# Reading the accumulators ahead of the gate, and other orders of the weights, y and masks, in a fused attention and MLP kernel

### Which function is being tuned?

```python
for t in range(S):
    state = alpha[:, :, t, :, None] * state + np.einsum('bhd,bhe->bhde', k[:, :, t], v[:, :, t])
    y[:, :, t] = np.einsum('bhd,bhde->bhe', q[:, :, t], state)
# x: [3072 tokens, 384]
h = x @ w_in              # [3072, 2048]
sp = np.where(h > 20.0, h, np.log1p(np.exp(np.minimum(h, 20.0))))
x = (h * np.tanh(sp)) @ w_out
h = np.maximum(x @ w_in2, 0.0)
out = h * h @ w_out2
```

### What does the change do?

- ACT runs `read_acc` ahead of the gate of iteration 3, and PE waits for the copy of each accumulator alone, not for all three.
- `y` has two buffers, and each 64-row half is announced and moved by itself.
- The weight stage has seven parts of two slices in place of three parts of four. Loads in the opening come in another order: both `move_y(0)` and `move_y(1)` are issued before `load_chunk(2)`.
- A chunk begins one iteration sooner (`4 * s - 6`); its step `x` comes at the same iteration as before, now last in it. In DVE's iteration the mask comes first of the chunk's steps. The splits of the weights are one iteration later in most places.

```diff
--- before.py
+++ after.py
@@ -29,14 +29,14 @@
 TILE = 4 * P
 WARM_UP = 14
 LAG = 3
-HSLOT, GSLOT, STAGES = 3, 4, 3
-WCH = 4
+HSLOT, GSLOT, STAGES = 3, 4, 7
+WCH = 8
 MPC = MT // WCH
 Q = 16
 MOVES = 4
 IT2 = N1 * MT
 LAST = (N1 + N2) * MT
-X_AT = 7
+X_AT = 8
 
 
 def tile_of(s):
@@ -45,7 +45,7 @@
 
 def begins(s):
 
-    return 4 * s - 5
+    return 4 * s - 6
 
 
 BEGUN = {begins(s): s for s in range(2, CHUNKS)}
...
-        y = sb("y", [P, W])
+        y = sb("y", [P, 2, W])
...
@@ -203,13 +204,15 @@
             def move_y(s):
 
 
-                sp.wait_ge(y_ready, s + 1)
                 wait(sp, xlo_ready, s - 1)
                 for half in range(2):
+                    sp.wait_ge(y_ready, 2 * s + half + 1)
                     rows = slice(half * HP, half * HP + HD)
-                    sp.dma_start(x_new[half * HD:(half + 1) * HD, s % 2, :, :], y[rows, 0:KD * P]).then_inc(y_moved, Q)
+                    sp.dma_start(x_new[half * HD:(half + 1) * HD, s % 2, :, :],
+                                 y[rows, s % 2, 0:KD * P]).then_inc(y_moved[s % 2], Q)
                     to = 2 * HD + half * HD // 3
-                    sp.dma_start(x_new[to:to + HD // 3, s % 2, :, :], y[rows, KD * P:W]).then_inc(y_moved, Q)
+                    sp.dma_start(x_new[to:to + HD // 3, s % 2, :, :],
+                                 y[rows, s % 2, KD * P:W]).then_inc(y_moved[s % 2], Q)
 
             def load_weights(use, c):
                 j = use * WCH + c
@@ -244,26 +247,32 @@
             for s in range(2):
                 load_chunk(s)
                 load_values(s)
-            load_weights(0, 0)
-            load_weights(0, 1)
+            for c in range(4):
+                load_weights(0, c)
+            move_y(0)
+            load_weights(0, 4)
+            load_weights(0, 5)
+            move_y(1)
             load_chunk(2)
             load_values(2)
-            load_weights(0, 2)
-            move_y(0)
-            load_chunk(3)
-            move_y(1)
-            load_values(3)
-            load_weights(0, 3)
             load_weights(1, 0)
             load_weights(1, 1)
+            load_weights(0, 6)
+            load_chunk(3)
+            load_values(3)
+            load_weights(1, 2)
+            load_weights(0, 7)
+            load_weights(1, 3)
             load_chunk(4)
             move_y(2)
             load_values(4)
-            load_weights(1, 2)
+            load_weights(1, 4)
+            load_weights(1, 5)
             load_chunk(5)
             move_y(3)
             load_values(5)
-            load_weights(1, 3)
+            load_weights(1, 6)
+            load_weights(1, 7)
             for s in range(6, CHUNKS + 2):
                 if s < CHUNKS:
                     load_chunk(s)
@@ -302,7 +311,7 @@
             def att_scores(s):
                 room = room_of(s)
                 pe.wait_ge(qq_ready, s + 1)
-                wait(pe, y_ready, before(s))
+                wait(pe, y_ready, 2 * before(s))
                 for p in range(PAIRS):
                     for row, bank in ((0, room.a), (HP, room.b)):
                         last = pe.matmul(bank[:, p, :], room.kk[row:row + HD, p, :],
@@ -361,11 +370,11 @@
                 if n in (0, N1):
                     pe.wait_ge(wlo_ready[1], n // N1 * MT + m + 1)
                 pe.wait_ge(glo_ready, it + 1)
-                if m == 0:
-                    wait(pe, res_ready, n * KD)
                 wide = slice(0, width(it))
                 gh, gl = g_hi[:, it % GSLOT, wide], g_lo[:, it % GSLOT, wide]
                 for c in range(KD):
+                    if m == 0 and n > 0:
+                        pe.wait_ge(res_ready, (n - 1) * KD + c + 1)
                     cols = slice(c * P, (c + 1) * P)
                     parts = ((wout_hi[:, m, cols], gh), (wout_hi[:, m, cols], gl), (wout_lo[:, m, cols], gh))
                     for i, (a, b) in enumerate(parts):
@@ -414,14 +423,15 @@
                 act.activation(kk_tok[:, :, :], room_of(s).t, ACT.Copy).then_inc(kktok_ready, 1)
 
             def att_y(s):
-                room = room_of(s)
+                room, slot = room_of(s), s % 2
                 act.wait_ge(y_done, s + 1)
-                wait(act, y_moved, s * MOVES * Q)
-                act.activation(room.pairs(y[0:HD, :]), room.a[0:HD, :, :], ACT.Copy)
-                act.activation(room.pairs(y[HP:HP + HD, :]), room.b[HP:HP + HD, :, :], ACT.Copy).then_inc(y_ready, 1)
+                wait(act, y_moved[slot], s // 2 * MOVES * Q)
+                for row, bank in ((0, room.a), (HP, room.b)):
+                    act.activation(room.pairs(y[row:row + HD, slot, :]), bank[row:row + HD, :, :],
+                                   ACT.Copy).then_inc(y_ready, 1)
 
             def att_x(s):
-                act.wait_ge(y_moved, (s + 1) * MOVES * Q)
+                act.wait_ge(y_moved[s % 2], (s // 2 + 1) * MOVES * Q)
                 wait(act, up_done, tiles_to_ring(s) * MT)
                 act.activation(x_hi[:, :, s % RING * P:(s % RING + 1) * P], x_new[:, s % 2, :, :],
                                ACT.Copy).then_inc(xhi_ready, 1)
@@ -460,42 +470,40 @@
             act.wait_ge(const_set, 3)
             att_kk_tok(0)
             att_y(0)
-            for m in range(MPC):
+            for m in range(4):
                 split_weights(0, m)
             att_kk_tok(1)
-            for m in range(MPC, 2 * MPC):
+            for m in range(4, 8):
                 split_weights(0, m)
             att_y(1)
             att_x(0)
-            for m in range(2 * MPC, 3 * MPC):
+            for m in range(8, 12):
                 split_weights(0, m)
             att_x(1)
             for it in range(LAST):
                 n, m = divmod(it, MT)
+                if m == LAG and n > 0:
+                    read_acc(n - 1)
                 if n < N1:
                     gate(it)
                 else:
                     read_h(it)
                 if it > IT2:
                     split_g(it - 1)
-                if m == LAG and n > 0:
-                    read_acc(n - 1)
-                if (s := chunk_at(it, X_AT)) is not None:
-                    att_x(s)
                 if (s := chunk_at(it, 3)) is not None:
                     att_kk_tok(s)
                 if (s := chunk_at(it, 4)) is not None:
                     att_y(s)
-                if it < MPC:
-                    split_weights(0, 3 * MPC + it)
-                if n == 0:
-                    split_weights(1, m)
-                if n == N1 - 1 and m > 0:
-                    split_weights(2, m - 1)
-                if it == IT2:
-                    split_weights(2, MT - 1)
-                if n == N1:
-                    split_weights(3, m)
+                if 2 <= it < 6:
+                    split_weights(0, 10 + it)
+                if 0 < it <= MT:
+                    split_weights(1, it - 1)
+                if IT2 - MT < it <= IT2:
+                    split_weights(2, (it - 1) % MT)
+                if IT2 < it <= IT2 + MT:
+                    split_weights(3, (it - 1) % MT)
+                if (s := chunk_at(it, X_AT)) is not None:
+                    att_x(s)
             split_g(LAST - 1)
             read_acc(N1 + N2 - 1)
 
@@ -613,8 +621,8 @@
                     square(it)
                 if it > 0:
                     split_g(it - 1)
-                if (s := chunk_at(it, X_AT)) is not None:
-                    att_x(s)
+                if (s := chunk_at(it, 3)) is not None:
+                    att_mask(s)
                 if (s := chunk_at(it, 5)) is not None:
                     att_state(s)
                 if (s := chunk_at(it, 0)) is not None:
@@ -623,20 +631,18 @@
                     att_scale(s)
                 if (s := chunk_at(it, 2)) is not None:
                     att_keep(s)
-                if (s := chunk_at(it, 3)) is not None:
-                    att_mask(s)
-                if it < 2 * MPC:
-                    split_weights(0, 2 * MPC + it)
-                if n == 0:
-                    split_weights(1, m)
-                if n == N1 - 1 and m > 0:
-                    split_weights(2, m - 1)
-                if it == IT2:
-                    split_weights(2, MT - 1)
-                if n == N1:
-                    split_weights(3, m)
+                if it < 8:
+                    split_weights(0, 8 + it)
+                if 0 < it <= MT:
+                    split_weights(1, it - 1)
+                if IT2 - MT < it <= IT2:
+                    split_weights(2, (it - 1) % MT)
+                if IT2 < it <= IT2 + MT:
+                    split_weights(3, (it - 1) % MT)
                 if (s := chunk_at(it, 0)) is not None:
                     att_decay(s)
+                if (s := chunk_at(it, X_AT)) is not None:
+                    att_x(s)
                 if N1 - 1 <= n < N1 + N2 - 1 and m in (6, 8, 10):
                     split_mid(n - N1 + 1, (m - 6) // 2)
             split_g(LAST - 1)
```

(3 more changed lines are left out.)

### What does the profiler show before the change?

How to read it: one execution, slowest core, us unless ns; L and a number is a source line. 1 busy time by engine, 2 the same in 40 slices (tenths; PEclk the granted TensorE clock), 3 DMA queues, 4 the chain that set the end, 5 groups by cost and what they waited for, 6 DMA issues and landing times.

```text
span 950.5 us, 13193 instructions
## 1 busy us (share of the span) xinstructions
PE 903.0 (95%) x5340; PEld 755.9 (80%) x5340; DVE 382.6 (40%) x669; ACT 310.8 (33%) x616; POOL 2.1 (0%) x11
## 2 busy tenths in 40 slices
PE   5888999999999999999989999899899899899898
PEld 5788988888888888888878788788788788788786
DVE  6655563344443344432223345333233243243222
ACT  4434333334233333332333433322322222222222
POOL 0000000000000000000000000000000000000000
PEclk9889999999999999999999999999999999999999
DMA  8422423110320311121132130010100100000000
GB/s 273 143 94 91 151 68 101 51 50 30 113 85 24 117 50 51 46 63 39 70 133 67 34 100 0 27 41 1 66 1 1 67 1 1 33 1 1 34 0 34
DMA packets 30988, 55.96 MB, mean 59 GB/s; under 512 B 3664, under 2 KB 16208, under 8 KB 30928
## 3 DMA queue, kind: packets, MB, share of 16 engines
q1 hardware_dynamic: 30928, 55.13, 17.8%
HBM read 40.96 MB, written 9.44 MB: 53 GB/s over the span
## 4 chain that ended last, share of the span: by engine, by line
PE 88%; ACT 3%; DMA 3%; issue 2%; DVE 2%; SPq 1%; ACTq 0%; DVEq 0%
PE acc_ps L372 40%; PE up_ps L354 13%; PE up_ps L356 13%; PE up_ps L355 13%; DMA stage<-w_out 2%; PE bank_a L308 2%; PE bank_a L331 2%; ACT res L457 2%; PE bank_a L325 2%; PE bank_t L313 1%; PE bank_t L339 1%; DVE score L549 1%; DMA x_new<-y 0%; SPq L212 0%; ACT g_hi L436 0%
## 5 line engine op out<-in xcount | busy, mean ns | idle before, releaser
L372 PE MATMUL acc_ps<-g_hi,wout_hi 128*128 128x512 f32 (+1 forms) x624 | 236.0, 378 | 20.1 <-ACT res L457 20.1
L354 PE MATMUL up_ps<-x_hi,win_hi 128*128 128x512 f32 (+1 forms) x624 | 236.2, 379 | 9.3 <-DVE x_lo L560 7.9
L355 PE MATMUL up_ps<-x_lo,win_hi 128*128 128x512 f32 (+1 forms) x624 | 233.6, 374 | 0.0
L356 PE MATMUL up_ps<-x_hi,win_lo 128*128 128x512 f32 (+1 forms) x624 | 233.5, 374 | 0.0
L372 PE MATMUL acc_ps<-g_hi,wout_lo 128*128 128x512 f32 (+1 forms) x624 | 233.0, 373 | 0.0
L372 PE MATMUL acc_ps<-g_lo,wout_hi 128*128 128x512 f32 (+1 forms) x624 | 233.0, 373 | 0.0
L572 DVE TENSOR_TENSOR g_lo<-h,g_hi 128x512 fp32r<-128x512 f32 (+1 forms) x208 | 133.7, 643 | 104.8 <-ACT g_hi L436 104.7
L566 DVE TENSOR_TENSOR h<-h 128x512 f32<-128x512 f32 x96 | 66.4, 692 | 260.5 <-ACT h L441 260.5
L434 ACT ACTIVATE h<-up_ps 128x512 f32<-128x512 f32 (+1 forms) x112 | 60.1, 537 | 285.6 <-PE up_ps L356 285.6
L372 PEld LDWEIGHTS acc_ps<-g_hi,wout_hi 128*128 128x128 f32 x624 | 117.8, 189 | 44.1 <-DVE g_lo L572 15.8
L441 ACT ACTIVATE h<-up_ps 128x512 f32<-128x512 f32 x96 | 57.4, 598 | 287.0 <-PE up_ps L356 287.0
(11 more groups left out here) (72 smaller groups left out, 576.7 us busy)
## 6 DMA issues: line engine op xcount, KB each, us to landing
att_in<-alpha SPq DMA_DIRECT2D x24, 258.5 KB, 3.0
att_in<-k SPq DMA_DIRECT2D x24, 256.0 KB, 4.0
att_in<-q SPq DMA_DIRECT2D x24, 256.0 KB, 4.2
stage<-w_in SPq DMA_DIRECT2D x8, 768.0 KB, 6.5
stage<-w_out SPq DMA_DIRECT2D x8, 768.0 KB, 4.9
att_in<-v SPq DMA_DIRECT2D x24, 192.0 KB, 2.6
att_in<-mid_dram SPq DMA_DIRECT2D x6, 768.0 KB, 6.0
mid_dram<-res SPq DMA_DIRECT2D x5, 768.0 KB, 5.2
```

The lines of the kernel that those rows point to most:

```text
L354: pe.matmul(bank, win_hi[:, c, w], x_hi[:, c, cols], start=(c == 0), stop=False)
L355: pe.matmul(bank, win_hi[:, c, w], x_lo[:, c, cols], start=False, stop=False)
L356: last = pe.matmul(bank, win_lo[:, c, w], x_hi[:, c, cols], start=False, stop=(c == KD - 1))
L372: last = pe.matmul(acc_ps[c][:, wide], a, b, start=(m == 0 and i == 0), stop=(m == MT - 1 and i == 2))
```

### How long did it take before?

| what | before |
|---|---|
| median of 3 runs | 957.54 us (956.13 to 958.26) |
| the profiled execution, its own time | 952.22 us |
| its span in the trace | 950.5 us |
| PE busy | 903.0 us (95%) |
| DVE busy | 382.6 us (40%) |
| ACT busy | 310.8 us (33%) |
| mean granted clock | 0.99 |

### What was predicted before the run?

The prediction took TensorE to bound the kernel, busy for 903 of 950.5 us. From 957.5 us it took 19.5 us for the accumulator copies and 6 us for the opening, giving 932 us, range 925 to 941 us.

### What happened to the run time?

Faster: a run takes 4.3% less time than it did.

| what | before | after |
|---|---|---|
| median, in the same comparison | 956.84 us (952.53 to 958.26, 4 runs) | 914.53 us (914.06 to 915.23, 4 runs) |
| the profiled execution, its own time | 952.22 us | 914.41 us |
| its span in the trace | 950.5 us | 912.7 us |
| PE busy | 903.0 us (95%) | 896.7 us (98%) |
| PE idle (span less busy) | 47.5 us | 16.0 us |

The ratio is 0.9566, with a 95% interval of 0.9534 to 0.9598. The forecast was 932 us with a range of 925 to 941 us: the direction was right, the gain much too small.

The account below looks back on a forecast made before the run.

Parts of the forecast that it names:

- The tile ends: Where `down` waits for copies out of the accumulators: copying ahead of iteration 3's gate was to save 19 to 20 us.
- 9 x 0.374 = 3.4 us for nine matmuls: At tile ends, PE's remaining `up` matmuls before it needs the accumulators, time enough for three ACT writes of 1.9 us.
- The further slack of waiting for each accumulator alone: At tile ends, PE's separate wait for each copy was to give extra slack; no size was given.
- the 6 us for the opening: At the kernel's start, the total saving expected from sooner x, masks first and smaller weight parts: 6 us.
- The first term: In the opening, two `y` buffers and moves no longer queued behind loads were to bring x some 4 us sooner.
- The second term: Between 20 and 80 us, masks first and smaller weight parts loaded ahead were to return 2 to 3 us of idle time.
- counted nothing for the clock: In the opening, the clock was 0.74 and 0.83 in two windows; no gain was included for it.
- Masks first in DVE's iteration: In the opening, this order, together with smaller weight parts, was to return 2 to 3 us of PE's idle time.
- x kept its iteration: The step of x stays in its iteration and PE's work is the same, so nothing is added after the opening.
- The case for slower: Chunk 2 loaded after both y moves starves scan, weights or masks: over 20 us lost, about 962 us; chance of slower 0.02.

Follow-up runs that it names:

- the accumulators' part alone: Kernel before with only ACT's copies out of the accumulators put ahead of iteration 3's gate and PE waiting for each copy alone: 929.32 us, ratio 0.975.

### Why was the prediction right in direction and wrong in size?

**The main cause.** In the queues of ACT and DVE, operations that waited stood in front of work that PE needed. At the ends of tiles ACT's gate stood ahead of the copies out of the accumulators: with the copies' order on ACT alone changed, the kernel took 929.6 us where the kernel before took 953.7 us. In the opening ACT stood still for parts of `w_out`, and DVE stood behind ACT: with the smaller stage parts, the new order of loads and the later splits added, the time fell from 929.3 to 921.0 us. With the attention's part as well (two y buffers, the sooner start, the place of mask and x) it fell to 914.5 us, mainly because DVE no longer waited for x in front of the masks.

The gain is 42.3 us by the medians, where 25.5 us were forecast. Of the 16.8 us between them 9.7 us lie in the opening and 2.6 us at the tile ends. The other 4.5 us lie in none of the traces, since the profiled execution of the kernel before took 952.2 us and its median is 956.8 us. Their cause stays open; among seven later runs of that kernel the fastest (950.7 us) had a mean granted clock of 0.992 and the slowest (957.0 us) one of 0.985.

**The tile ends were right in mechanism and somewhat short.** The forecast took 19 to 20 us from the listed wait of 20.1 us. Lined up by iteration, the traces show 21.2 us in seven tile ends and 0.9 us in three others, and the kernel with this part alone has all of it. The listed wait is less than the stop costs: at the first of the seven the record of the wait says 2.74 us, and the iteration is 2.99 us longer.

**"9 x 0.374 = 3.4 us for nine matmuls" was a wrong term that happened not to matter.** The records of matmuls overlap: each is 0.39 us long, and the next starts after 0.227 us, so nine take 2.04 us. ACT's three copies took 1.57 us in a row and still fit: they ended at 459.02 us, and `down` started at 459.29 us. That is 0.27 us to spare, where the forecast had 1.5 us. The further slack of waiting for each accumulator alone wasn't needed: without it the kernel took 929.6 us, with it 929.3 us.

**The step that failed is the 6 us for the opening.** It measured 15.7 us, up to the first matmul of iteration 48. The first term, 4 us for an earlier x, was too large: `up` started 2.2 us sooner, and with the new order of loads but one y buffer it started as soon. The second term, 2 to 3 us for the masks and the smaller weight parts, was far too small: iterations 0 to 16 took 48.2 us in place of 57.8 us, 9.6 us less. Iterations 16 to 36, past the 20 to 80 us that the forecast looked at, took another 4.0 us less, and none of it with x put back in front of the mask. And the forecast explicitly counted nothing for the clock: of the 15.7 us, 11.4 us are idle time of PE (from 217.4 - 194.5 = 22.9 to 201.7 - 190.2 = 11.5 us), and 4.3 us are busy time, with the same matmuls.

It sized the opening by PE's list of waits, and took less than half even of the 7.0 us listed there for the masks, all of which came back. The list also names the last link alone. The waits of the other engines in the first 100 us of the kernel before had the first link:

```profile
DVE wout_lo L588 <- ACT wout_hi L409: 23.1, 7, 5.3
ACT wout_hi L409 <- DMA stage<-w_out: 18.0, 4, 6.0
```

One instance in the timeline of the kernel before shows the whole chain (SP's issues, ACT's split, DVE's split, PE's next attention step):

```profile
51.18 0.59 SPq L212 DMA_DIRECT2D x_new<-y  x1
51.82 0.58 SPq L201 DMA_DIRECT2D att_in<-v  x1
52.45 0.43 SPq L227 DMA_DIRECT2D stage<-w_out  x1
```

```profile
57.33 0.52 ACT L409 ACTIVATE wout_hi<-stage 128x384 fp32r<-128x384 f32 x1 [5.99 <-DMA stage<-w_out]
```

```profile
57.88 0.56 DVE L588 TENSOR_TENSOR wout_lo<-stage,wout_hi 128x384 fp32r<-128x384 f32 x1 [4.75 <-ACT wout_hi L409]
```

```profile
61.66 0.42 PE L325 MATMUL bank_a<-qq,kept 48*48 48x128 f32 x1 [1.88 <-DVE score L549]
```

SP issued the part behind a move of y, and ACT could start on it 4.9 us later. ACT had then stood still for 5.99 us with the next gate behind the split, and DVE for 4.75 us; DVE's masks came late, and PE was left with 0.34 us of work in the 2 us from 60. Then the clock fell, as windows of 2 us show:

```profile
58.00:60.00 2.00, 1.33 (x9) 1.13 (x9) 2.00 (x6) 2.00 (x7) 0.00 (x0) 1.00 0.24 88
60.00:62.00 2.00, 0.34 (x4) 0.37 (x6) 2.00 (x5) 1.22 (x4) 0.00 (x0) 0.84 0.00 0
62.00:64.00 2.00, 2.00 (x22) 1.64 (x20) 1.72 (x5) 0.00 (x0) 0.00 (x0) 0.50 0.00 0
64.00:66.00 2.00, 2.00 (x29) 1.98 (x26) 0.00 (x0) 0.47 (x1) 0.00 (x0) 0.50 0.00 0
66.00:68.00 2.00, 2.00 (x14) 1.91 (x13) 0.70 (x2) 1.23 (x3) 0.00 (x0) 0.50 0.06 15
68.00:70.00 2.00, 2.00 (x18) 2.00 (x18) 2.00 (x4) 0.45 (x2) 0.00 (x0) 0.95 0.22 56
```

From before 62 to past 68 us PE counts as busy, at 0.50 of its clock (1.2 in place of 2.4 GHz): the wait of 1.88 us that PE's list shows is followed by more than six microseconds in which half the speed is lost and nothing is listed. Iterations 8 to 12, around this stretch, take 13.0 us in the kernel after, where they took 18.9 us. In all, up to iteration 48, the clock stands at half for 17.1 us in the kernel before and for 6.8 us in the kernel after.

What such an idle stretch costs differs between executions of nearly the same kernel. Two that do the same work in iterations 12 to 16, one with and one without the wait for each accumulator alone, both had PE wait 1.88 us for the masks there. In the one where PE stood idle 0.8 us longer in all the clock fell to 0.50, and its busy time was 3.0 us longer with the same matmuls (19.0 us in place of 15.2 us); in the other it stayed.

Within the weights' part, seven smaller stage parts and the new order of loads, together with four splits of the first `w_in` moved on ACT, gave 6.0 us (929.3 to 923.4 us), and splitting all later weights one iteration later gave some 2.4 us (to 921.0 us). ACT's waits for `w_out` fell from 18.1 to 9.9 and 4.6 us. Stage and order were not tried apart from each other.

**"Masks first in DVE's iteration" named the wrong move.** Masks shared their iteration with one other attention step, x, seven iterations behind the start of its chunk, and x kept DVE waiting for ACT's x_hi, up to 5.5 us at once, 106.0 us in all before and 21.4 us after. In the kernel after no other step of a chunk is left in DVE's iteration with the mask, so to be first among them does nothing; what counts is that x is no longer ahead of the mask. With x put back into the mask's iteration and in front of it, and all else as after, the kernel took 920.1 us in place of 914.5 us, and DVE's wait was 107.3 us. Whether x behind the mask in one iteration would do as well was not run. The forecast said that x kept its iteration, which is true, and missed that the mask had left it. The attention's part without the weights' part took the kernel from 929.3 to 924.3 us, and its trace is 1.3 us behind that of the accumulators' part alone at iteration 16 and 4.0 us faster from there to iteration 36; ACT's waits for `w_out` stayed at 17.9 us.

**The case for slower did not come.** Loading chunk 2 only behind both moves of y starved nothing: DVE waited once for a chunk's load, 2.6 us for the first one, as in the kernel before. By the forecast's own sum the 962 us of this case would have taken a loss of 30 us in the opening, not "over 20 us".

### What carries over to other kernels?

Size what an idle stretch costs by lining two points of the work up in time, or by the granted clock beside the idle time; the list of waits of the bounding engine names the last link of a chain and leaves out the work that follows at half the clock. A clock that falls in one execution need not fall in another that differs by less than a microsecond of idle time, so compare several runs before a loss or gain of a few microseconds is put down to an edit. Read the longest waits of the engines that feed it as well, and ask of each in-order queue what stands ahead of the operation that the bounding engine needs: a copy behind a gate, a mask behind an operation that waits for another engine, a load behind a move. Before costing a row of matmuls, take the distance of their starts, not the recorded length of one.

### What did the runs show of the hardware?

Matmuls of 128x512 in this float format start 0.227 us apart, as at 480.90, 481.13 and 481.35 us of the kernel before, and 128x256 ones 0.12 us apart, as at 58.67, 58.79 and 58.91 us. Twice the columns add 0.107 us and not 0.12 us, so some 13 ns of the distance don't grow with the columns. At half the clock the matmuls of 128x256 start 0.213 us apart, less than twice as long, as at 26.05, 26.26 and 26.47 us of the kernel before, where the clock of the window is 0.52. The Trainium skill, "TensorE: Matmul & The Clock Gate", section "Wait — 56ns, not 53.3ns?", gives 215.7 ns for 512 columns at the full clock, so this kernel's matmuls are 11 ns slower than that; the measurement decides here. By the same section of the Trainium skill, columns over the clock, 256 columns at 1.2 GHz take 213 ns, an estimate with which the trace agrees.

The first of the seven long tile ends stops PE for 2.74 us by the record and costs 2.99 us by the start times (the six behind it cost 3.04 us each). Of the rest, 0.16 us is the end of the matmul before, which is recorded 0.39 us after its start where a next one could have started after 0.227 us, and 0.08 us lies in the first matmul after the stop, whose successor starts after 0.31 us and not 0.227 us.
